# Linear attention and two MoE layers in fp32: tiles of 384 tokens instead of 288, output products with 512 moving columns, rows sent straight into expert order

## The diff under test

Much of the kernel is rewritten. The first layer now runs over 6 tiles of 384 tokens. Its gate and value products move 384 columns; in its output product the hidden activations are the weights and `wo` (512 columns) moves, so that rows come out with tokens on partitions. The row is copied by ACT, turned once for the router, and sent by POOL with an indirect DMA straight to its slot in `xd_dram` (E x 576 rows of 528 floats; float 512 holds the token number, 513 the gate), which is filled beforehand with empty rows. An expert's 576 rows are then loaded with two plain DMAs. Per expert the hidden product keeps 288 columns in two halves; the output product moves 512 columns of `w2` for four groups of 128 slots and, for the last 64 slots, two matmuls whose weights hold high and low parts side by side. The outputs need no turn. The tensors are laid out by the host so that a partition's part of a load is contiguous. The first expert's raw weights are loaded in the last tile over the first layer's weights as these are used up, and three pieces of `w1` are split there. The h buffers go from 4 to 2; a tile's four `X` products now stand together at the end of the tile before.

```diff
-G = 96
+T = 384
+NB = T // P
+KB = 5
+XW = 528
-    rows_dram = nc.dram_tensor("moe1_rows", (N + 1, D), F32, kind="Internal").ap()
-    slot_dram = nc.dram_tensor("slot_table", (E * SLOTS, 2), U32, kind="Internal").ap()
+    xd_dram = nc.dram_tensor("dispatched", (E * SLOTS, XW), F32, kind="Internal").ap()
...
+            fill(slot_rows[:, 0:E * SLOTS // P // 2], row_buf[:, 0:1, :], 2)
...
+            fill(slot_rows[:, E * SLOTS // P // 2:], row_buf[:, 0:1, :], 2)
...
+            fill(out_rows, row_buf[:, 1:2, 0:D], 2)
...
+            for j in range(PIECES2):
+                sp.wait_ge(val_summed, FC * LAST + 2 * j + 2)
+                load_piece2(e0, None, "w1", j)
+                load_piece2(e0, None, "w2", j)
+            for j in range(NB):
+                sp.wait_ge(scattered[j], 16 * NT)
+            sp.wait_ge(out_summed, NB * FC * NT)
+            load_slots(e0)
...
+            def send(t, j):
+
+                pool.wait_ge(filled, 16 * 6)
+                pool.wait_ge(routed, t + 1)
+                pool.indirect_dma_start(xd_dram[:, :], bass.IndirectOffsetOnAxis(ap=slot[:, j:j + 1], axis=0),
+                                        row_buf[:, j, :], None, bounds_check=E * SLOTS - 1,
+                                        oob_is_err=False).then_inc(scattered[j], 16)
...
-                for c in range(KC):
-                    if f == 0 and not is0(u):
-                        pe.wait_ge(x2_set, KC * u + c + 1 - KC)
-                    cols, ps = slice(P * c, P * (c + 1)), acc_ps[c][:, 0:HALF]
-                    pe.matmul(ps, wo_hi[:, f, cols], h_hi[:, s, :], start=f == 0, stop=False)
-                    pe.matmul(ps, wo_hi[:, f, cols], h_lo[:, s, :], start=False, stop=False)
-                    pe.matmul(ps, wo_lo[:, f, cols], h_hi[:, s, :], start=False, stop=f == FC - 1).then_inc(out_summed, 1)
+                for j in range(NB):
+                    if f == 0 and t:
+                        pe.wait_ge(row_copied, NB * (t - 1) + j + 1)
+                    rows, ps = slice(P * j, P * (j + 1)), acc_ps[j][:, :]
+                    pe.matmul(ps, h_hi[:, s, rows], wo_hi[:, f, :], start=f == 0, stop=False)
+                    pe.matmul(ps, h_lo[:, s, rows], wo_hi[:, f, :], start=False, stop=False)
+                    pe.matmul(ps, h_hi[:, s, rows], wo_lo[:, f, :], start=False, stop=f == FC - 1).then_inc(out_summed, 1)
+
+            def layer1(n, ps, hi, lo, done, ready=None):
+                f = n % FC
+                product(ps[:, 0:T], [(hi[:, f, P * c:P * (c + 1)], lo[:, f, P * c:P * (c + 1)], x_hi[:, c, :], x_lo[:, c, :])
+                                     for c in range(KC)], ready).then_inc(done, 1)
...
+                if t < LAST:
+                    for c in range(KC):
+                        job("X", t + 1, c)
...
+                    pe.matmul(ps, e_hi[:, s, rows], hi, start=f == 0, stop=False)
+                    pe.matmul(ps, e_lo[:, s, rows], hi, start=False, stop=False)
+                    pe.matmul(ps, e_hi[:, s, rows], lo, start=False, stop=f == FC2 - 1).then_inc(y_summed, 1)
+
+                both = e_hi[:, s, 4 * P:SLOTS + TAIL]
+                pe.matmul(y_ps[4][:, :], both, hi, start=f == 0, stop=False)
+                pe.matmul(y_ps[4][:, :], both, lo, start=False, stop=f == FC2 - 1).then_inc(y_summed, 1)
```

More of the change, by code:

```diff
@@ new lines, in _, with scatter, store @@
+            for one in LAST_ROWS:
+                job(*one)
+            def scatter(i, j):
+                rows = TAIL if j == 4 else P
+                pool.indirect_dma_start(out[:, :], bass.IndirectOffsetOnAxis(ap=slot_id[0:rows, j:j + 1], axis=0),
+                                        y_row[0:rows, j, :], None, bounds_check=N - 1,
+                                        oob_is_err=False).then_inc(y_stored, 16)
+            def store(i):
+                kept = i + 2
+                pool.wait_ge(slots_kept, kept)
+                pool.tensor_tensor(spare[:, :], ident[0:1, 0:1], ident[0:1, 1:2], ALU.add).then_inc(spare_set, 1)
+                for j in range(5):
+                    pool.wait_ge(filled, 16 * 6)
+                    pool.wait_ge(y_set[j], kept)
+                    scatter(i, j)
@@ L568, in tile, with high @@
+            def high(i, kind, j):
+                raw_w, hi, _ = weights2(kind, j)
+                act.wait_ge((w1_loaded if kind == "w1" else w2_loaded)[j], 16 * i + 16)
+                act.activation(hi, raw_w, ACT.Copy).then_inc(w1_hi_set if kind == "w1" else w2_hi_set, 1)
+            for one in FIRST:
+                job(*one)
+                if one in SPLIT_AFTER:
+                    split_piece(SPLIT_AFTER[one])
+            for t in range(NT):
                 for f in range(FC):
-                    n = FC * u + f
+                    n = FC * t + f
@@ new lines, in _ @@
+                    if n >= 2:
+                        act.wait_ge(out_summed, NB * (n - 2) + NB)
+                    act.activation(h_hi[:, f % 2, :], act_buf[:, f % 2, :], ACT.Copy).then_inc(h_hi_set, 1)
+                    for one in side(t, f, 2):
+                        job(*one)
+                    if t == LAST and f in SPLIT_IN_LAST:
+                        high(0, "w1", SPLIT_IN_LAST[f])
+                if t < LAST:
+                    for c in range(KC):
+                        job("X", t + 1, c)
@@ new lines, in _, with slots_high @@
+            for one in LAST_ROWS[:9]:
+                job(*one)
+            act.wait_ge(val_summed, FC * NT)
+            high(0, "w2", 0)
+            for one in LAST_ROWS[9:]:
+                job(*one)
+            for j in range(1, PIECES2 - 1):
+                high(0, "w2", j)
+            def slots_high(i, u):
+                act.wait_ge(d_turned, 5 * i + u + 1)
+                c, ps = UNITS[u]
+                if c is None:
+                    act.activation(d_hi[:, :, 4 * P:SLOTS], ps[:, 0:KC * TAIL].rearrange("p (c n) -> p c n", c=KC),
+                                   ACT.Copy).then_inc(d_hi_set, 1)
+                else:
+                    act.activation(d_hi[:, c, 0:4 * P], ps[:, :], ACT.Copy).then_inc(d_hi_set, 1)
@@ new lines, in expert @@
+            def expert(i, last=False):
+                for f in range(FC2):
+                    for s in range(2):
+                        act.wait_ge(h1_summed, 2 * FC2 * i + 2 * f + s + 1)
+                        act.wait_ge(y_summed, SUMS0 + 5 * FC2 * i + 5 * (f - 1))
+                        act.activation(e_hi[:, f % 2, HALF * s:HALF * (s + 1)], (gate_ps, val_ps)[s][:, 0:HALF],
+                                       ACT.Relu).then_inc(e_hi_set, 1)
+                    if f in SPLIT_LATE:
+                        high(i, *SPLIT_LATE[f])
+                    if f in SPLIT_NEXT and not last:
+                        high(i + 1, *SPLIT_NEXT[f])
+                if not last:
+                    for u in range(5):
+                        slots_high(i + 1, u)
+                act.wait_ge(y_set[4], i + 1)
+                act.wait_ge(y_summed, SUMS0 + 5 * (FC2 * i + FC2 - 1) + 5)
+                act.activation(y_tail[:, :], y_ps[4][TAIL:P, :], ACT.Copy).then_inc(y_tail_set, 1)
@@ L684, in _ @@
+            expert(n, last=True)
         @block.vector
         def _(dve):
-            dve.memset(v_buf[:, :, :, :, DH:DH + 1].rearrange("g s h j o -> g (s h j) o"), 1.0).then_inc(dve_consts, 1)
-            dve.memset(kv_bd[:, :, :], 0.0).then_inc(dve_consts, 1)
+            for j in range(5):
+                dve.sem_inc(y_set[j], 1)
+            dve.sem_inc(slots_kept, 1)
+            dve.memset(kv_bd[:, :, :, :], 0.0).then_inc(dve_consts, 1)
             dve.memset(ones[:, :], 1.0).then_inc(dve_consts, 1)
@@ L940, in _, with product @@
         def _(pe):
-            def product(ps, pairs, wait=None):
-                for n, (whi, wlo, xhi, xlo) in enumerate(pairs):
-                    if wait:
-                        wait(n)
-                    last = n == len(pairs) - 1
+            def product(ps, parts, ready=None):
+                for n, (whi, wlo, xhi, xlo) in enumerate(parts):
+                    if ready:
+                        ready(n)
                     pe.matmul(ps, whi, xhi, start=n == 0, stop=False)
                     pe.matmul(ps, whi, xlo, start=False, stop=False)
-                    mm = pe.matmul(ps, wlo, xhi, start=False, stop=last)
+                    mm = pe.matmul(ps, wlo, xhi, start=False, stop=n == len(parts) - 1)
@@ new lines, in job @@
+                    for h in range(2):
+                        for j in range(KB):
+                            mm = pe.matmul(side_ps[1][DH * h:DH * (h + 1), 0:DH + 1], k_of(n)[:, j, DH * h:DH * (h + 1)],
+                                           v_of(n)[:, j, h, :], start=j == 0, stop=j == KB - 1)
+                    mm.then_inc(kv_summed, 1)
+                if kind == "D":
+                    c, = more
+                    take(side_ps[2], qT_ready, KC * t + c + 1)
+                    pe.wait_ge(q_normed, NB * t + NB)
```

(117 more changed lines are left out.)

1332 lines of the change are left out of this document (565 added, 767 removed), and 16 rows, old and new, of tables (ATTENTION, FIRST, FIRST_ATTENTION).

## The program it belongs to

```python
# q, k, v: (4, 8, 576, 64)
q_s = softmax(q, axis=-1); k_s = softmax(k, axis=2)
kv = einsum('bhsd,bhse->bhde', k_s, v)
attn = einsum('bhsd,bhde->bhse', q_s, kv)
x = attn.transpose(0, 2, 1, 3).reshape(2304, 512)
gate = 1.0 / (1.0 + exp(-(x @ w_gate)))          # w_gate, w_val: 512 x 1536
x = gate * (x @ w_val) @ w_out                   # w_out: 1536 x 512
logits = x @ w_route                             # 512 x 8
expert_idx = argmax(logits); gate_w = softmax(logits)[expert_idx]
# each token goes to its expert's next free slot; a token beyond capacity 576 is dropped
h = maximum(disp @ w1[e], 0)                     # w1: 8 x 512 x 1024
out[token] = gate_w[token] * (h @ w2[e])         # w2: 8 x 1024 x 512
```

## Where the time went without the edit

| | us |
|---|---|
| median of 3 runs | 833.96 (832.7 to 834.91) |
| span of the profiled execution | 832.1 |
| PE busy | 778.8 (94%) |
| PE weight load busy | 764.7 (92%) |
| DVE busy | 500.0 (60%) |
| ACT busy | 261.9 (31%) |
| POOL busy | 232.6 (28%) |

### Profiler output for the unedited kernel

The page is one execution under the profiler, slowest core; times in us unless marked ns, Lnnn a source line. Parts: engine busy times, 40 slices in busy tenths (PEclk is TensorE's granted clock), DMA queues, the critical chain, the costliest instruction groups (busy, mean ns, idle before and its releaser), DMA issues.

```text
span 832.1 us, 16520 instructions
## 1 busy us (share of the span) xinstructions
PE 778.8 (94%) x6081; PEld 764.7 (92%) x6081; DVE 500.0 (60%) x843; ACT 261.9 (31%) x531; POOL 232.6 (28%) x236
## 2 busy tenths in 40 slices
PE   2899999999999999999999999996399999999995
PEld 1799999999999999999999999995399999999995
DVE  7787689666577866659867665555334525435421
ACT  2744242322133333114332212124123423335211
POOL 4666333121323321224222131113204033131111
PEclk9999999999999999999999999997599999999998
DMA  9998312103004000301310100017254515410001
GB/s 205 299 322 35 69 44 58 30 2 85 16 3 101 10 21 10 91 4 27 75 29 1 30 1 2 2 29 225 67 198 128 162 47 162 136 57 28 28 29 30
DMA packets 83775, 60.32 MB, mean 72 GB/s; under 512 B 46836, under 2 KB 73464, under 8 KB 83704
## 3 DMA queue, kind: packets, MB, share of 16 engines
q1 hardware_dynamic: 79672, 49.88, 23.7%
q0 software_dynamic: 4032, 9.47, 3.9%
HBM read 45.12 MB, written 14.21 MB: 71 GB/s over the span
## 4 chain that ended last, share of the span: by engine, by line
PE 87%; DVE 5%; issue 4%; DMA 2%; POOL 1%; ACT 0%; SPq 0%; DVEq 0%; POOLq 0%
PE gate_ps L947 8%; PE val_ps L947 8%; PE gate_ps L949 8%; PE val_ps L949 8%; PE gate_ps L948 8%; PE val_ps L948 8%; PE acc_ps L1019 6%; PE acc_ps L1021 6%; PE acc_ps L1020 6%; PE acc_ps L1138 4%; PE acc_ps L1140 4%; PE acc_ps L1139 4%; PE attn_ps L979 2%; PE misc_ps L1052 2%; DVE k_part L709 2%
## 5 line engine op out<-in xcount | busy, mean ns | idle before, releaser
L756 DVE RECIPROCAL act_buf<-act_buf 128x288 f32<-128x288 f32 x96 | 187.5, 1953 | 3.3
L431 POOL TENSOR_TENSOR h_lo<-act_buf,h_hi 128x288 fp32r<-128x288 f32 x96 | 77.4, 806 | 354.0 <-ACT h_hi L582 354.0
L582 ACT ACTIVATE h_hi<-act_buf 128x288 fp32r<-128x288 f32 x96 | 42.7, 445 | 276.4 <-DVE act_buf L760 276.4
L947 PE MATMUL gate_ps<-x_hi,wg_hi 128*128 128x288 f32 x384 | 120.3, 313 | 3.0 <-issue 3.0
L947 PE MATMUL val_ps<-x_hi,wv_hi 128*128 128x288 f32 x384 | 117.8, 307 | 0.7 <-DVE act_buf L760 0.7
L1019 PE MATMUL acc_ps<-h_hi,wo_hi 128*128 128x288 f32 x384 | 117.0, 305 | 0.7 <-POOL h_lo L431 0.7
L949 PE MATMUL gate_ps<-x_hi,wg_lo 128*128 128x288 f32 x384 | 114.2, 297 | 0.0
L949 PE MATMUL val_ps<-x_hi,wv_lo 128*128 128x288 f32 x384 | 113.7, 296 | 0.0
L1021 PE MATMUL acc_ps<-h_hi,wo_lo 128*128 128x288 f32 x384 | 113.3, 295 | 0.0
L1020 PE MATMUL acc_ps<-h_lo,wo_hi 128*128 128x288 f32 x384 | 113.2, 295 | 0.0
L948 PE MATMUL gate_ps<-x_lo,wg_hi 128*128 128x288 f32 x384 | 112.9, 294 | 0.0
(11 more groups left out here) (196 smaller groups left out, 1673.0 us busy)
## 6 DMA issues: line engine op xcount, KB each, us to landing
w_raw<-in_moe_w SPq DMA_DIRECT2D x32, 512.0 KB, 5.0
v_buf<-in_v SPq DMA_DIRECT2D x32, 144.0 KB, 3.8
out_rows<-zeros SPq DMA_DIRECT2D x1, 4608.0 KB
moe_rows<-shared SPq DMA_DIRECT2D x24, 192.0 KB, 2.1
k_buf<-in_k SPq DMA_DIRECT2D x14, 288.0 KB, 4.0
q_buf<-in_q SPq DMA_DIRECT2D x28, 144.0 KB, 3.4
wg_raw<-in_moe_w_gate SPq DMA_DIRECT2D x6, 512.0 KB, 7.7
wv_raw<-in_moe_w_val SPq DMA_DIRECT2D x6, 512.0 KB, 8.9
```

What stands on the lines that cost most here:

```text
L431: pool.tensor_tensor(h_lo[:, f % H_SLOTS, :], act_buf[:, f % 2, :], h_hi[:, f % H_SLOTS, :].bitcast(F32), ALU.subtract).then_inc(h_lo_set, 1)
L582: act.activation(h_hi[:, f % H_SLOTS, :], act_buf[:, f % 2, :], ACT.Copy).then_inc(h_hi_set, 1)
L756: dve.reciprocal(buf, buf).then_inc(gate_step, 1)
L947: pe.matmul(ps, whi, xhi, start=n == 0, stop=False)
```

## Timing with the edit

Run time went up by 0.83%.

The changed kernel takes 841.69 us (839.68 to 842.51, 4 runs) where the kernel before took 834.43 us beside it: a ratio of 1.0083, 95% interval 1.0067 to 1.010. It is slower by 7 us. The profiled executions are 837.5 and 832.1 us long, so the traces have 5.4 us of it.

A forecast was written before the change was run, and what follows sets the result against it. The prediction took TensorE, through the pace of its matmuls, to bound nearly the whole span; -12 -11 -3 -3 -6 -2 -3 +8 +5 = -27 us gave 807 us, range 774 to 826.

The forecast's parts named there:

- Product time in the first layer: First layer's large matmuls: 11 ns over the columns is a cost per matmul; 1080 fewer matmuls give -12 us.
- the rate per column: Rival for the first layer's matmuls: the 131 ns are a rate per column, so nothing is gained, time near 820 us.
- Key-value products and turns in the first layer: First layer: 24 fewer turns of rows, -3 us; key-value products with 20 instead of 24 passes in 12 pairs, -3 us.
- Waits in the first layer: X products together at a tile's end wait for ACT and DVE, about 1.6 us at 5 borders, +8 us.
- First gate product: Start: comes some 6 us earlier than 35.7 us, with 384 instead of 576 tokens of queries and contiguous loads.
- Passage to the experts: Chain between first layer and experts: one DMA leg less, so its 18.9 us wait shrinks by 2 us.
- Experts: Experts: 96 transposes of outputs on TensorE go away, -11 us; expert borders add +5 us.
- Tail: After the last product: the 11 us of tail lose 3 us.
- The way that the prediction named for a slower kernel: Filling 14 MB of DRAM delays tile 0's rows and keys by tens of us, about 845 us; slower had chance 0.08.

## Review

### Why the prediction was wrong

**What decided the outcome.** The change does make TensorE's work shorter, and the kernel is slower because TensorE now stops in front of its side work (turns, which are transposes, and the small products of attention and routing put between the large ones) and because its first gate product comes 4.1 us later. TensorE takes its matmuls in program order, so a turn or a small product whose input DVE or ACT has not finished holds up all the large products behind it. In the first layer such waits were 3.7 us before and are 23.5 us after, 19.8 us more, where the whole kernel lost 7.3 us. With only three places in the order of the side work changed (the third of the X products, queries times a key-value product, put behind an output step; one turn of rows a site earlier, a site being a third of a step; the key-value products two sites later) the changed kernel took 824.6 us instead of 841.7; with the first attention reordered too, 820.3 us, 1.7% less than the kernel before. The Trainium skill says, in "TensorE: Matmul & The Clock Gate", section "Step-by-step: what each phase is for", that matmuls stay in program order and only weight loads are pulled ahead; the trace agrees as to the matmuls, by the 2.9 us for which TensorE stood at 90.3 us before one turn while a gate product stood ready behind it.

Point by point, forecast against the profiled executions (832.1 and 837.5 us):

- **Product time in the first layer: forecast -12 us, measured about half of it.** The prediction took the 11 ns above the columns as a cost per matmul, equal at all widths, with 1080 fewer matmuls. In the kernel it grows with the width: 12.6 ns at 288 columns (132.6 ns, the mean over the layer's gaps without a wait), 14 at 384 (173.6 ns in the stretch from 88.03 to 89.94 us, 174.5 over the layer) and 20 at 512 (233.3 ns, six of them from 136.44 to 137.84 us). So 3456 at 132.6 ns become 1728 at 173.6 and 648 at 233.3 ns, 458.3 against 451.2 us, -7 us, and -5 us with 174.5 ns. The outcome lies between the prediction's cost per matmul (-12 us) and the rate per column that it named as a rival (no gain). Alone on the chip the same widths take 132, 174 and 228 ns, and 448 columns 205 ns: 12 to 18 ns above the columns.
- **Key-value products and turns in the first layer: forecast -6 us.** All of TensorE's busy time in the layer fell from 529.0 to 519.4 us, by 9.6 us; 5 to 7 are the large products, so 3 to 4 us is what the rest brought.
- **Waits in the first layer: forecast +8 us, measured 19.8 us more than before. This is the step that failed.** The prediction looked for waits at one place only, the X products at the five borders between tiles, and priced them at 1.6 us each; all other side work it put at nothing, without a reason. The X products waited for 0.95 us each, 4.8 us in all. Nearly all of the rest stands at places it took as free: turns of key maxima (5.3 and 2.6 us), key-value products (3.6 and 1.8 us), turns of rows (3.4 us). Why they wait is read from the two kernels and was not tested piece by piece. The partners' steps had grown (the reciprocal of a step takes DVE 2.55 us instead of 1.95 us). For a key pair (the keys of two heads, prepared together) the turn of the maximum stood 3 or 4 sites before its spread and this 5 or 6 before the product, and now 2 and 3; with a site of about 1.6 us before and 2.1 us after (a third of a step's large products, an estimate from the paces above) that is 5 to 6 us and 8 to 10 us, and now 4 and 6 us. And the first tile now prepares four key pairs and a tile of queries while the weights are still being split, where the first tile before had only X products. There TensorE waited for 10.0 us. The fill of the rows sent to the experts had no part in it: with 9.4 of the 14 MB of fills left out the kernel took 841.7 us, unchanged.
- **First gate product: forecast 6 us earlier, measured 4.1 us later** (39.79 instead of 35.71 us). The prediction counted the work that falls away (384 instead of 576 tokens of queries, contiguous loads) and not the order of what is left. DVE, ACT, POOL and TensorE wait in turn for each other between the steps, and a weight split stood in front of key jobs on ACT and DVE though its load landed only at 10.4 us. With nothing changed but the order (the queries' normalisation earlier, the weight splits later), the first gate product came at 34.58 us and the kernel took 834.0 us. A first attempt that reordered the keys and left the queries' normalisation late brought nothing (842.0 us, 6.25 us of waiting for POOL).
- **Passage to the experts: forecast -2 us, measured +1.3 us.** The chain until the rows arrive got shorter much as forecast: from the last output matmul to the first turn of an expert's row it is 24.4 us instead of 27.1. (The one wait at its end shrank by more, from 18.9 to 13.3 us, but waits for the router's choice and for the end of the ranks, 1.5 and 3.4 us, now come before it.) What the prediction left out stands behind it: 20 turns of rows, and 1.5 us of waiting for the last low part, lie between the rows' arrival and the first product (607.41 to 613.31 us) where before there were 12 turns (596.36 to 598.25 us), 4.0 us more. Loading the first expert's weights early is worth 3.5 us of the passage in the profiled execution: undone, it was 33.8 us.
- **Experts: forecast -11 and +5, measured -7.2 us.** The sum is right, its parts less so. The turned outputs are gone and TensorE is busy for 8.4 us less, not 11; the waits at the three borders are 1.3 us in all, not 5. The two errors cancel.
- **Tail: forecast -3, measured -2.5 us.** Right.

Together: -27 forecast, +5.4 in the traces. Of the 32 us between, 11 to 12 are waits in the first layer, 8 its shorter saving, 10 the start and 3 the passage, and the experts give back 1. The way that the prediction named for a slower kernel (fills that delay the first tile) did not occur; the time of 845 us given for it is close only by accident.

A wait can cost more than its row says. With 12.4 us of waits removed by the three moves, the first layer became 15.7 us shorter, and TensorE was busy for 3.1 us less with the same matmuls (516.3 instead of 519.4 us). One way is plain at one place: after the 2.93 us wait at 90.3 us the granted clock is 0.50 (93.30 to 95.00 us) and the next gate products start 0.46 and then 0.32 us apart, the pace of 1.2 GHz, against 0.17 us at 2.4 GHz, until about 96.2 us. That is about 1.5 us more, worked out from these starts. After the other waits of 0.5 to 1.8 us in the layer the pace stayed that of 2.4 GHz, and the run with the three moves has a stretch at the lower clock too (mean granted clock 0.93 from 80 to 100 us, here 0.91), so the clock does not explain the 3.3 us; what does stays open.

```profile
93.21 0.44 PE L878 MATMUL side_ps<-ident,k_part 128*128 128x128 f32 x1 [2.93 <-DVE k_part L673]
93.33 0.66 PE L860 MATMUL gate_ps<-x_hi,wg_hi 128*128 128x384 f32 x1
93.79 0.52 PE L861 MATMUL gate_ps<-x_lo,wg_hi 128*128 128x384 f32 x1
```

Left open: whether the kernel before would also gain from a better order of its first attention (it was not tried; in its first layer there are only 3.7 us of waits to gain), and what a tile of 384 tokens would bring if the first tile's preparation of keys were moved off the weight splits.

### What to carry to other kernels

Where one engine works at 94% and in order, any change of tile size is also a change of the distances between its side jobs and the engines that feed them: forecast those waits job by job, for the first tile apart from the later ones, before believing a saving in busy time. When a restructured kernel comes out slower while its bottleneck engine is busy for less time, read the waits of that engine and move the jobs they stand at; here three moves were worth 17 us, more than twice what the change had cost. A cost read at one width (11 ns at 288 columns) should be read at the new widths before it is multiplied: it was 14 ns at 384 and 20 at 512, and took half of the forecast saving. And move a job only after looking at which other jobs use its bank and what the other engine does between the two, since a blind spreading of all jobs cost 7 us.

### What the runs showed of the hardware

- An fp32r matmul with new 128x128 weights took its columns at 2.4 GHz plus 12 to 18 ns at the widths from 256 to 512 columns (alone, one execution), and 112 and 110 ns at 192 and 128 columns, so going below 192 columns saved next to nothing. The Trainium skill ("TensorE: Matmul & The Clock Gate", section "Back-to-back issue gap") gives 2.5 ns above the columns for the isolated gap of one matmul and 131 ns for a sustained one of 512 columns; for fp32r the measurement decides against both (228 ns alone, 233 ns in the kernel). Its section "LDWEIGHTS (loading the stationary operand)" gives 128/1.2 = 107 ns for a weight load, which lies close to these 110 to 112 ns; that the load sets them was not tested here.
- The addition of one in the gate (DVE L743) takes 0.36 us at three steps of the changed kernel's first tile and 0.89 to 2.23 us at the other nine. At eight of these nine it ends 0.21 to 0.23 us after a POOL instruction ends, at one of them like this (104.84 + 2.38 = 107.22 us, against 105.21 + 2.23 = 107.44 us):

```profile
105.21 2.23 DVE L743 TENSOR_SCALAR act_buf<-act_buf 128x384 f32<-128x384 f32 x1 [1.98 <-ACT act_buf L532]
```

```profile
104.84 2.38 POOL L417 TENSOR_TENSOR wo_lo<-wo_lo_stage,wo_hi 128x1024 fp32r<-128x1024 f32 x1
```

  The Trainium skill ("SBUF — State Buffer", section "SBUF: two separate sides") says that DVE and GpSimd share one pair of ports as an exclusive lock for the whole instruction, as far as DVE is concerned for an operation in a 2-port perf mode or with two inputs in SBUF; the eight rows agree with such a lock, and which mode the addition ran in the profile does not show. The reciprocal behind it keeps its 2.55 us beside a POOL instruction. Together the nine additions are 7.8 us longer than nine of 0.36 us, all of it DVE time in the first tile; how much of the first tile's 10.0 us of waits comes from it no run here measured.
